# Another order of the halves of two chained MLPs, with activations held in PSUM

**Profiler page.** How to read it: one execution, slowest core, us unless ns; L and a number is a source line. 1 busy time by engine, 2 the same in 40 slices (tenths; PEclk the granted TensorE clock), 3 DMA queues, 4 the chain that set the end, 5 groups by cost and what they waited for, 6 DMA issues and landing times.

```text
span 1204.3 us, 15887 instructions
## 1 busy us (share of the span) xinstructions
PE 1188.3 (99%) x5266; PEld 978.9 (81%) x5266; DVE 1042.4 (87%) x1747; ACT 791.8 (66%) x1427; POOL 3.0 (0%) x9
## 2 busy tenths in 40 slices
PE   8989999999999999999999999999999999999998
PEld 7868888788888888888888888888888888888877
DVE  8999898897989989898898988979899898977765
ACT  5876666666666666667666666666666666667654
POOL 1000000000000000000000000000000000000000
PEclk9999999999999999999999999999999999999999
DMA  7320102011010101101011020110101010000001
GB/s 219 111 62 9 42 14 50 8 18 39 14 50 13 43 8 19 46 15 50 3 20 42 14 51 9 18 38 16 49 14 47 4 20 8 14 14 6 8 1 27
DMA packets 112422, 37.74 MB, mean 31 GB/s; under 512 B 101338, under 2 KB 107990, under 8 KB 112340
## 3 DMA queue, kind: packets, MB, share of 16 engines
q1 hardware_dynamic: 112196, 36.54, 12.7%
q10 hardware_dynamic: 144, 0.20, 0.0%
HBM read 24.89 MB, written 6.29 MB: 26 GB/s over the span
## 4 chain that ended last, share of the span: by engine, by line
DVE 59%; PE 20%; ACT 14%; issue 6%; DMA 0%; ACTq 0%; DVEq 0%
DVE act_lo L794 16%; DVE act_full L805 11%; PE hidden L426 10%; DVE act_full L822 9%; ACT act_hi L598 7%; DVE mixed L713 5%; DVE product L708 5%; DVE curve L802 4%; ACT curve L617 3%; PE sum_main L460 2%; PE sum_tail L461 2%; PE sum_tail L458 2%; PE sum_main L456 2%; PE sum_main L457 2%; ACT curve L610 1%
## 5 line engine op out<-in xcount | busy, mean ns | idle before, releaser
L598 ACT ACTIVATE act_hi<-act_full 128x512 fp32r<-128x512 f32 x512 | 323.2, 632 | 353.2 <-DVE act_full L805 246.1
L794 DVE TENSOR_TENSOR act_lo<-act_full,act_hi 128x512 fp32r<-128x512 f32 x512 | 349.6, 687 | 116.8 <-ACT act_hi L598 112.9
L426 PE MATMUL hidden<-in_hi,up_hi 128*128 128x512 f32 x512 | 201.0, 393 | 8.3 <-issue 4.7
L460 PE MATMUL sum_main<-act_lo,down_hi 128*128 128x512 f32 x511 | 200.7, 393 | 2.4 <-DVE act_lo L794 1.3
L426 PE MATMUL hidden<-in_tail,up_tail_hi 128*128 128x512 f32 x512 | 199.9, 390 | 0.2 <-DVE in_tail L733 0.2
L426 PE MATMUL hidden<-in_lo,up_hi 128*128 128x512 f32 x512 | 199.9, 390 | 0.0
L426 PE MATMUL hidden<-in_hi,up_lo 128*128 128x512 f32 x512 | 199.8, 390 | 0.0
L426 PE MATMUL hidden<-in_tail,up_tail_lo 128*128 128x512 f32 x512 | 199.6, 390 | 0.0
L456 PE MATMUL sum_main<-act_hi,down_hi 128*128 128x512 f32 x511 | 199.3, 390 | 0.0
L458 PE MATMUL sum_tail<-act_hi,down_tail 128*128 128x512 f32 x511 | 199.3, 390 | 0.0
L457 PE MATMUL sum_main<-act_hi,down_lo 128*128 128x512 f32 x511 | 199.3, 390 | 0.0
(11 more groups left out here) (97 smaller groups left out, 1049.8 us busy)
## 6 DMA issues: line engine op xcount, KB each, us to landing
x_win<-in_x SPq DMA_DIRECT2D x14, 960.0 KB
out<-raw_up SPq DMA_DIRECT2D x360, 16.0 KB, 1.5
in_lo<-result SPq DMA_DIRECT2D x224, 16.0 KB, 1.8
raw_down<-in_moe_w_out SPq DMA_DIRECT2D x8, 384.0 KB, 4.4
raw_up<-in_moe_w_in SPq DMA_DIRECT2D x8, 256.0 KB, 3.2
raw_up_tail<-in_moe_w_in SPq DMA_DIRECT2D x16, 128.0 KB, 4.0
logits<-in_weight_gen SPq DMA_DIRECT2D x16, 112.0 KB, 2.2
end_main<-result SPq DMA_DIRECT2D x112, 16.0 KB, 1.8
```

The lines of the kernel that those rows point to most:

```text
L426: last = nc.tensor.matmul(bank[:, :], w[m][:, c * P:(c + 1) * P], v[m][b][:, :], start=k == 0, stop=k == 4)
L460: nc.tensor.matmul(main[:, :], down_hi[m][:, c, :], lo[:, :], start=False, stop=final)
L598: nc.scalar.activation(act_hi[q % 4][:, :], act_full[q % 2][:, :], ACT.Copy).then_inc(act_hi_ready, 1)
L794: nc.vector.tensor_tensor(act_lo[q % 4][:, :], act_full[q % 2][:, :], act_hi[q % 4][:, :].bitcast(FP32), ALU.subtract).then_inc(act_lo_rea ...
```

**Starting point.**

| what | value |
|---|---|
| median of three runs | 1207.29 us |
| profiled execution: its own time | 1206.13 us |
| profiled execution: span | 1204.3 us |
| PE busy | 1188.3 us (99%) |
| DVE busy | 1042.4 us (87%) |
| ACT busy | 791.8 us (66%) |
| POOL busy | 3.0 us |
| chain that ended last | DVE 59%, PE 20%, ACT 14%, issue 6% |
| ACT `act_hi<-act_full`, SBUF source | x512, 632 ns |
| ACT `curve<-hidden`, PSUM source (L610) | x256, 582 ns |

**Reference program.**

```python
# attention: softmax over 7 taps per head, then a causal weighted sum of 7 rows
w = softmax(weight_gen)                        # 2 x 4096 tokens, 8 heads, 7 taps
x_unf = x_pad[:, idx, :]                       # token s sees rows s-6 .. s
x = einsum('bshk,bskhg->bshg', w, x_unf)       # 8192 x 192
# first MLP
h = x @ w_in                                   # 192 -> 2048
g = np.where(h >= 1, h, np.where(h <= -1, 0.0, (h + 1) ** 2 / 4))
x = g @ w_out                                  # 2048 -> 192
# second MLP
h = x @ w_in2
g = h - np.tanh(h)
out = g @ w_out2
```

**Patch.** From the third tile on the order of halves becomes: second MLP of tile s, first of s+1, first of s+1, second of s. Both MLPs of a tile use one pair of sum banks, which alternates by tile. `act_full` is gone: the activation is written back into its `hidden` bank, so `act_hi` and `act_lo` read PSUM, and PE takes that bank again only after `act_lo`. In the first two tiles the first MLP goes clamp, then square, then max (`direct`); the pipeline is drained after tile 0's first MLP, with three of tile 1's transposed products behind the last down matmuls. The lo parts of the weights are computed by GpSimd in place of VectorE. `end`, the input split (`turn`) and `mid` get other slots, and in the first MLP `lo(q-1)` now stands ahead of the mixing step, not behind it.

```diff
-        MID_AT = (4, 5, 6)
+        MID_AT = (4, 4, 5)
+        MID_ORDER = (1, 0, 2)
         END_AT = (5, 6, 7)
...
             return [
-                Half(FIRST, ahead, 0, n0, end=ended, attention=mixing(mixed, 2, (1, 2, 3))),
-                Half(SECOND, now, 0, n0 + HC, attention=mixing(mixed, 5, (0, 1, 2, 4, 5, 6))),
-                Half(FIRST, ahead, 1, n0 + 2 * HC, flip=mixed if mixes else None, flip_at=2,
-                     attention=mixing(mixed, 11, (0, 1))
-                     + (attend(soft, SOFTMAX, (3, 4, 6, 6, 7, 7), exp=5) if softens else [])),
-                Half(SECOND, now, 1, n0 + 3 * HC, mid=ahead, turn=mixed if mixes else None, turn_at=(2, 3),
-                     attention=mixing(soft, 0, (0, 1))),
+                Half(SECOND, now, 0, n0, end=ended, turn=ahead, turn_at=(4, 5),
+                     attention=(attend(mixed, SOFTMAX[2:], (0, 0, 0, 0)) if mixes else []) + mixing(0, (1, 2, 3, 4))),
+                Half(FIRST, ahead, 0, n0 + HC, attention=mixing(4, (1, 4, 7))),
+                Half(FIRST, ahead, 1, n0 + 2 * HC, attention=mixing(7, (1, 4))),
+                Half(SECOND, now, 1, n0 + 3 * HC, mid=ahead, flip=mixed if mixes else None, flip_at=4,
+                     attention=mixing(9, (0, 1, 2, 3)) + (attend(soft, SOFTMAX[:2], (6, 6), exp=7) if softens else [])),
             ]
...
+            for piece in range(2 * PIECES):          # GpSimd
...
+                    pool.wait_ge(weights_hi, piece * PARTS + part + 1)
+                    nc.gpsimd.tensor_tensor(lo, raw, hi.bitcast(FP32), ALU.subtract).then_inc(weights_lo, 1)
...
                 if ph.h == 0 and q == 0 and m == SECOND:
-                    pe.wait_ge(mid_ready, ph.s + 1)
+                    pe.wait_ge(mid_hi_ready, ph.s + 1)
                 if n >= 4:
-                    pe.wait_ge(act_ready, n - 3)
+                    pe.wait_ge(act_lo_ready, n - 3)
...
+                if ph.drain:
+                    for q in range(HC - LAG, HC):
+                        down(ph, q)
+                    for step in ph.last_products:
+                        turn_product(TILE1.s, step)
...
-                nc.scalar.activation(act_hi[q % 4][:, :], act_full[q % 2][:, :], ACT.Copy).then_inc(act_hi_ready, 1)
+                nc.scalar.activation(act_hi[q % 4][:, :], hidden[q % 4][:, :], ACT.Copy).then_inc(act_hi_ready, 1)
...
-                    for tile, steps, _ in ph.attention:      # VectorE, one slot
-                        for step, slot in steps:
-                            if slot == q:
-                                attention_step(tile, step)
-                    if ph.flip is not None and q == ph.flip_at:
-                        flip(ph.flip.s)
+                    if q == 0 and before is not None and before.kind == FIRST and not before.drain:
+                        lo(before, HC - 1)
                     if ph.kind == FIRST and q > 0:
                         lo(ph, q - 1)
-                    if q == 0 and before is not None and before.kind == FIRST:
-                        lo(before, HC - 1)
+                    extra(ph, q)
                     if ph.kind == FIRST:
                         dve.wait_ge(square_ready, ph.l0 + q + 1)
-                        nc.vector.tensor_tensor(act_full[q % 2][:, :], h[:, :], c[:, :],
+                        nc.vector.tensor_tensor(h[:, :], h[:, :], c[:, :],
                                                 ALU.max).then_inc(act_ready, 1)
```

More of the change, by code:

```diff
@@ L81, in mixing_and_mlps @@
         logits = [sb(f"logits{b}", [P, J * H, K]) for b in range(2)]
-        probs = sb("probs", [P, J * H, K])
+        probs = [sb(f"probs{b}", [P, J * H, K]) for b in range(2)]
         top = sb("top", [P, J * H])
@@ L142, in mixing_and_mlps @@
         down_done = sem("down_done")
-        att_step = sem("att_step")
+        soft_step = sem("soft_step")
+        mix_step = sem("mix_step")
         product_turned = sem("product_turned")
@@ L193, in attend, with bank_of @@
             return [(tile, list(zip(steps, slots)), exp)]
+        def bank_of(tile):
+            return (tile.s + 1) % 2
         class Half:
             def __init__(self, kind, tile, h, n0, attention=(), flip=None, flip_at=None, turn=None, turn_at=(),
-                         mid=None, end=None, splits=(), new_weights=False, sums=None, mid_sums=FIRST,
-                         turn_products=()):
+                         mid=None, end=None, splits=(), new_weights=False,
+                         turn_products=(), last_products=(), direct=False, drain=False):
                 self.kind, self.s, self.parity, self.h, self.n0 = kind, tile.s, tile.parity, h, n0
@@ L215, in __init__ @@
                 self.mid, self.end, self.splits, self.new_weights = mid, end, splits, new_weights
-                self.sums = kind if sums is None else sums
-                self.mid_sums = mid_sums
+                self.sums, self.last_products, self.drain = bank_of(tile), last_products, drain
+                self.direct, self.c0 = direct and kind == FIRST, 0
         def tile_of(c):
@@ L223, in body, with mixing @@
         def body(c):
-            n0 = c * (2 * CH) + CH
+            n0 = (6 + 4 * (c - 1)) * HC
             ended, now, ahead, mixed, soft = (tile_of(c + d) for d in (-1, 0, 1, 2, 3))
             mixes, softens = mixed.s < TILES, soft.s < TILES
-            def mixing(tile, first, slots):
-                return attend(tile, MIXING[first:first + len(slots)], slots) if tile.s < TILES else []
+            def mixing(first, slots):
+                return attend(mixed, MIXING[first:first + len(slots)], slots) if mixes else []
             return [
-                Half(FIRST, ahead, 0, n0, end=ended, attention=mixing(mixed, 2, (1, 2, 3))),
-                Half(SECOND, now, 0, n0 + HC, attention=mixing(mixed, 5, (0, 1, 2, 4, 5, 6))),
-                Half(FIRST, ahead, 1, n0 + 2 * HC, flip=mixed if mixes else None, flip_at=2,
-                     attention=mixing(mixed, 11, (0, 1))
-                     + (attend(soft, SOFTMAX, (3, 4, 6, 6, 7, 7), exp=5) if softens else [])),
-                Half(SECOND, now, 1, n0 + 3 * HC, mid=ahead, turn=mixed if mixes else None, turn_at=(2, 3),
-                     attention=mixing(soft, 0, (0, 1))),
+                Half(SECOND, now, 0, n0, end=ended, turn=ahead, turn_at=(4, 5),
[4 more added lines that the diff above has]
+                     attention=mixing(9, (0, 1, 2, 3)) + (attend(soft, SOFTMAX[:2], (6, 6), exp=7) if softens else [])),
             ]
@@ L257, in mixing_and_mlps @@
[L257 to L264, removed]
@@ L265, in mixing_and_mlps @@
-            Half(SECOND, Tile(0, 0), 1, 5 * HC, new_weights=True, mid=TILE1, turn=TILE2, turn_at=(2, 3),
-                 attention=attend(TILE3, MIXING[:2], (0, 1))),
+            Half(FIRST, Tile(0, 0), 0, 0, direct=True, new_weights=True,
+                 attention=attend(TILE1, SOFTMAX, (2, 3, 5, 5, 6, 6), exp=4),
+                 splits=((0, 1, 2), (1, 1, 3), (2, 2, 0), (3, 2, 1), (5, 2, 2), (6, 2, 3), (7, 3, 0))),
+            Half(FIRST, Tile(0, 0), 1, HC, direct=True, new_weights=True, drain=True,
+                 last_products=PRODUCTS[:3],
+                 attention=attend(TILE2, SOFTMAX, (0, 1, 3, 3, 4, 4), exp=2) + attend(TILE1, PRODUCTS[:3], (5, 6, 7)),
+                 splits=((0, 3, 1), (1, 3, 2), (2, 3, 3), (3, 4, 0), (4, 4, 1), (5, 4, 2), (6, 4, 3))),
@@ new lines, in mixing_and_mlps @@
+            Half(SECOND, Tile(0, 0), 0, 2 * HC, new_weights=True,
+                 turn=TILE1, turn_at=(5, 6), turn_products=tuple(zip((1, 2, 3, 4), PRODUCTS[3:])),
+                 attention=attend(TILE1, PRODUCTS[3:], (0, 1, 2, 3)),
+                 splits=((0, 5, 0), (0, 5, 1), (1, 5, 2), (2, 5, 3))),
+            Half(FIRST, TILE1, 0, 3 * HC, direct=True,
+                 attention=attend(TILE2, MIXING[:4], (1, 3, 5, 7)),
+                 splits=((0, 6, 0), (1, 6, 1), (2, 6, 2), (3, 6, 3), (4, 7, 0), (5, 7, 1), (6, 7, 2), (7, 7, 3))),
@@ L267, in mixing_and_mlps @@
+            Half(FIRST, TILE1, 1, 4 * HC, direct=True,
+                 attention=attend(TILE2, MIXING[4:9], (0, 2, 4, 5, 7))),
+            Half(SECOND, Tile(0, 0), 1, 5 * HC, new_weights=True, mid=TILE1, flip=TILE2, flip_at=4,
+                 attention=attend(TILE2, MIXING[9:], (0, 1, 2, 3)) + attend(TILE3, SOFTMAX[:2], (6, 6), exp=7)),
         ]
@@ L269, in mixing_and_mlps @@
             HALVES += body(c)
-        HALVES += [Half(SECOND, tile_of(TILES - 1), h, 2 * CH * TILES - CH + h * HC, sums=FIRST,
+        HALVES += [Half(SECOND, tile_of(TILES - 1), h, 2 * CH * TILES - CH + h * HC,
                         end=(tile_of(TILES - 2), None)[h]) for h in range(2)]
+        curves = 0
+        for half in HALVES:
+            if not half.direct:
+                half.c0, curves = curves, curves + HC
         block = ctx.enter_context(nc.Block())
@@ L425, in up @@
                         pe.wait_ge(x_lo_ready, ph.s * 2 + k - 1)
```

(123 more changed lines are left out.)

106 lines of the change are left out of this document (53 added, 53 removed).

**Predicted.** It took PE and the VectorE-ScalarE hand-over loop to bind at once, the loop without slack: 1207.3 + 45 (14 tiles) - 9 (start) = 1243 us, 8 times in 10 between 1212 and 1262 us.

**Outcome.** The edit cost 4.6% of the run time.

The changed kernel takes 1263.37 us (1261.44 to 1264.03, four runs) against 1207.46 us of the kernel before on the same chip. The ratio is 1.0462, 95% interval 1.0444 to 1.048. The profiled execution has a span of 1259.6 us against 1204.3.

What follows compares the result with a forecast made beforehand.

Steps and rivals of the forecast that it cites:

- What binds the kernel: Steady tiles: PE covered 72.86 of 73 us, and the VectorE-ScalarE hand-over loop takes 72.98 us a tile, without slack.
- Mixing steps behind act_lo: First MLP: a mixing step no longer fills the 0.36 us wait ahead of act_lo; 5 x 0.36 = 1.8 us a tile.
- The steps of `end` and the border of two first halves: Tiles: `end` in second-MLP slots behind act_lo, 1.5 us; restart between adjacent first halves and four softmax steps, 1.5 us.
- Gain from reading PSUM: Tiles: ScalarE reading PSUM gives back (632 - 582) ns x 32 = 1.6 us a tile.
- Net +3.2 us a tile: Tiles: the loop's added terms less the PSUM gain, 45 us over 14 tiles.
- The start gains 9 us: Start: 4.71 us wait at the second-MLP switch and lower clock mostly vanish, VectorE loses weight splits; about 9 us off.
- The way to the other side: Tiles: PSUM shortens VectorE operations or waits overlap better, PE alone binds, only the start's gain left, 1198 us; faster 0.13.

**Why the prediction was right in direction and 20 us short.**

**Main cause.** The changed kernel is slower because its order makes the loop of hand-overs between VectorE and ScalarE longer: 76.60 us a tile against 72.98 before. In that order act_lo, which has to wait for ScalarE, stands ahead of work that needs no waiting. With the mixing steps, the input split and the steps of `end` ahead of act_lo, and nothing else changed, the kernel took 1227.5 us instead of 1263.4. Under the loop lies a second cost, which the change brought unintended: matmuls 0.2333 us apart and not 0.2267. It comes from where the tensors lie in SBUF. Removing it alone, by unused bytes in SBUF, gave back 5.7 us (1257.7 us); removing both gave 1199.6 us. So with the faster matmuls in both runs VectorE's order is worth 58.1 us. An estimated 0.3 us a tile of that is the input split, which stood behind act_lo in the kernel before too. The new order of the halves is not what costs the time: it was kept in all these runs, and 1199.6 us is below the kernel before (1207.2 us beside it).

**Where the 20 us went.** The prediction was 1243 us, 45 us more in the tiles and 9 us less in the start. In the profiles the 14 tiles cost 54.7 us, 9.7 more than forecast, the start gained 1.4 us, 7.6 less, and 2.1 us came behind the last tile's `mid`, where nothing was forecast. The steps that failed are the start's gain and the size of the tile term, and the slower matmuls were no term at all.

**What binds the kernel (loop and matmuls at once, the loop without slack): right.** In the kernel before the two are 0.4 us apart (72.98 and 320 x 0.2267 = 72.5 us a tile), so 4 us added to the loop come out in the time nearly whole. DVE at 87% busy looked like slack and wasn't. Its idle time in the middle tiles is waiting for ScalarE, for act_hi or for a curve, mostly 0.3 to 0.7 us at a time, in chunks that have nothing to fill it.

**Mixing steps behind act_lo, 1.8 us a tile: right, slightly small.** The first-MLP slot with a mixing step takes 2.84 us, and 2.41 us with that step ahead of act_lo again, so 5 x 0.43 = 2.2 us.

**The steps of `end` and the border of two first halves, 3.0 us together: about right.** A slot with two operations behind act_lo took 3.42 us, the chunk at the border 2.97 us, 1.00 more than one within a half. No run separates these terms. By difference (3.6 us measured, less 2.2 for mixing, plus 1.1 for PSUM) they and whatever else moved come to 2.5 us a tile.

**Gain from reading PSUM, 1.6 us a tile: right in sign, too large.** act_hi fell from 632 to 599 ns, not to the 582 ns of a function that already read PSUM: 1.1 us a tile. The Trainium skill, "VectorE: DVE Perf Modes", section on the TRN2 errata, has 224 cycles of fixed cost for ScalarE from SBUF and 172 from PSUM, at 1.2 GHz. An estimate from these is 43 ns of difference; measured are 33 ns, and the measurement decides. The gain is real: the activations held in PSUM, as the only edit to the kernel before, made it 0.24% faster (1204.24 us).

**Net +3.2 us a tile, 45 us in all: mis-sized.** Measured are +3.6 us in a middle tile and 54.7 us over the 14 tiles. The last tile adds more than its share: without mixing the kernel before ran it in 68.9 us, the changed one in 75.5 us, of which 1.9 us are the slow rhythm. What the other 4.7 us are is open.

**The start gains 9 us: this step failed.** It gained 1.4 us. TensorE's one wait of 4.71 us at the switch to the second MLP should have vanished under the drain; it became waits at three places instead. What PE waited for up to `mid` of tile 1 came to 9.1 us in the kernel before and 9.8 us in the changed one (us in total, times, longest; the second line has 0.2 us from elsewhere):

```profile
PE sum_main L481 <- ACT act_hi L628: 3.1, 3, 1.4
PE hidden L453 <- DVE in_tail L778: 2.1, 2, 1.9
PE sum_main L495 <- DVE result L743: 1.3, 1, 1.3
PE sum_main L495 <- DVE mixed L743: 1.2, 1, 1.2
```

Busy by stretch of the changed kernel (stretch, us, then busy us and count of PE, PEld, DVE, ACT and POOL, the granted clock, DMA share, GB/s):

```profile
48.00:52.00 4.00, 2.31 (x10) 1.17 (x8) 3.85 (x7) 2.52 (x5) 1.85 (x2) 1.00 0.00 1
52.00:56.00 4.00, 2.63 (x9) 1.71 (x8) 2.50 (x4) 0.83 (x2) 0.00 (x0) 0.78 0.85 215
...
60.00:64.00 4.00, 2.76 (x15) 1.96 (x14) 2.13 (x3) 2.03 (x4) 0.23 (x1) 1.00 0.00 0
64.00:68.00 4.00, 2.67 (x20) 2.11 (x18) 3.40 (x5) 2.30 (x5) 3.63 (x3) 1.00 0.00 0
...
80.00:84.00 4.00, 2.07 (x10) 1.35 (x9) 2.48 (x5) 0.86 (x2) 0.00 (x0) 1.00 0.00 2
```

PE is idle for 3.1 us in the drain (waits for act_hi), 2.6 us in the product turns, which wait for VectorE, and 1.9 us ahead of tile 1 (`in_tail`), 7.6 us in all. The lower clock didn't vanish either: behind the idle time of the drain the mean granted clock was 0.78 from 52 to 56 us, as it was 0.68 from 80 to 84 us in the kernel before. VectorE's order costs here as well: with the mixing steps, the input split and `end` ahead of act_lo, `mid` of tile 1 stood at 133.94 us and not 137.85. With 1152 unused bytes in SBUF as the only edit it stood at 136.32, so the slow matmuls took 1.5 us of the start's gain. What GpSimd and the drain are worth by themselves was not run.

**Not seen at all: the matmul rhythm.** The diff shows it only as a tensor more and a tensor less. With 1152 unused bytes set ahead of the tensors, which restores 0.2267 us, the time fell by 5.7 us (1263.37 to 1257.66), which brings it inside the predicted range of 1212 to 1262 us. In the profiles, 4.2 us apart, 1.5 us of that lie in the start, 1.9 in the last tile and 1.1 behind it, and the middle tiles keep their length.

**The way to the other side** (PSUM at both ends shortens VectorE's operations, or waits overlap better, leaving PE alone to bind at 1198 us) didn't occur: act_lo takes 687 ns from either memory. With act_lo behind the other work again and 128 unused bytes in SBUF, PE alone does bind the tiles, and the kernel took 1199.6 us. That this is near 1198 is in part luck: the 1198 were the start's 9 us alone, and in the profile of that run the start gained 3.5 us and the 14 tiles 2.3 us, with 1.0 us lost behind them. (The profiled executions are 4.8 us apart, the medians 7.6.)

**What to carry to other kernels.**

Where two engines hand every chunk back and forth in program order, write down one slot as a chain, with every operation where it stands: work put ahead of an operation that waits is free up to the length of the wait, work put behind it is paid in full. Compare the sum over a tile with the matmuls' time, not with busy shares; two bounds 0.4 us apart need both to be moved. After a change that adds or drops an SBUF tensor, compare the start-to-start time of the matmuls in both traces before anything else is blamed on the schedule.

**What the runs showed of the hardware.**

The start-to-start time of the same 128x512 matmuls, at a granted clock of 1.00, depended on where tensors lie in SBUF: 0.2267 us in the kernel before, with or without its activations in PSUM, and in the two variants of the changed kernel with unused bytes ahead of the moved tensors, 0.2324 to 0.2333 us in the changed kernel and in its three variants without them (VectorE's order put back, activations in SBUF, both). 128 bytes and 1152 bytes both restored it; moving the activations between PSUM and SBUF changed nothing. Counted in TensorE cycles of 2.4 GHz, 0.2267 and 0.2333 us are 544 and 560 for 512 columns. The Trainium skill, "TensorE: Matmul & The Clock Gate", section "Wait — 56ns, not 53.3ns?", has N / 2.4 plus about 2.5 ns, 215.7 ns for 512 columns; neither rhythm of this kernel reaches that.

The change had moved the tensors from `top` to the curves by 896 bytes and those behind by 3200 bytes the other way. Both pads bring all of them back to their old place modulo 256 bytes (896 + 128 = 1024 and 896 + 1152 = 2048, 3200 - 128 = 3072 and 3200 - 1152 = 2048). That fits such a rule but doesn't show it: all four are multiples of 512 and 1024 as well. Which tensor matters stays open too, as no other displacement was run.

In the slow layout the rhythm was 0.2324 us in some tiles and 0.2333 us in others, constant from one pause of PE to the next. Where PE never paused, it kept 0.2333 us for 4575 matmuls on end.
